# Decay matrices as exponentials of clamped differences of running log decays, and routing products inside pairs 3 to 6

**Trace summary.** How to read it: one execution, slowest core, us unless ns; L and a number is a source line. 1 busy time by engine, 2 the same in 40 slices (tenths; PEclk the granted TensorE clock), 3 DMA queues, 4 the chain that set the end, 5 groups by cost and what they waited for, 6 DMA issues and landing times.

```text
span 408.8 us, 9424 instructions
## 1 busy us (share of the span) xinstructions
PE 377.7 (92%) x2714; PEld 348.8 (85%) x2715; DVE 286.5 (70%) x533; ACT 227.0 (56%) x409; POOL 182.6 (45%) x215
## 2 busy tenths in 40 slices
PE   0899998899999999999999999979899999999883
PEld 0658887699999999999999999868789898998773
DVE  6989999668655787576975888669348856426741
ACT  6736873554456645655446765474256866525840
POOL 6413344335556666343253554024422884623471
PEclk9979999999999999999999999999999999999999
DMA  7979764344233322342456457532317995821110
GB/s 188 297 269 322 239 184 150 107 136 130 80 103 94 110 72 55 87 156 75 138 161 190 164 174 257 185 99 86 142 44 256 357 334 172 299 78 35 31 36 14
DMA packets 30516, 62.45 MB, mean 153 GB/s; under 512 B 9150, under 2 KB 20929, under 8 KB 29842
## 3 DMA queue, kind: packets, MB, share of 16 engines
q1 hardware_dynamic: 28610, 56.58, 43.7%
q0 software_dynamic: 1808, 5.31, 4.0%
q10 hardware_dynamic: 64, 0.15, 0.1%
HBM read 55.17 MB, written 5.85 MB: 149 GB/s over the span
## 4 chain that ended last, share of the span: by engine, by line
PE 72%; DMA 8%; DVE 6%; issue 5%; SPq 4%; ACT 3%; POOL 2%; DVEq 0%; POOLq 0%; ACTq 0%
PE ps L1761 7%; PE ps L1763 7%; PE ps L1762 7%; PE ps L1725 5%; PE ps L1727 5%; PE ps L1726 5%; PE ps L1945 4%; DMA wout_t<-w_out_t 3%; PE ps L1947 3%; PE ps L1946 3%; PE ps L1878 3%; PE ps L1730 3%; PE ps L1729 3%; PE ps L1880 3%; PE ps L1879 2%
## 5 line engine op out<-in xcount | busy, mean ns | idle before, releaser
L988 ACT ACTIVATE soft<-ps 128x384 f32<-128x384 f32 x64 | 31.5, 492 | 68.6 <-PE ps L1730 66.9
L1281 DVE SCALAR_TENSOR_TENSOR gsum<-ps,soft 128x384 f32<-128x384 f32 x64 | 35.6, 557 | 41.5 <-ACT soft L996 40.9
L739 POOL TENSOR_TENSOR win_lo<-win_raw,win_hi 128x256 fp32r<-128x256 f32 x32 | 27.2, 850 | 83.4 <-DVE win_hi L1266 83.0
L1761 PE MATMUL ps<-wout_hi,ghi 128*128 128x336 f32 x192 | 61.0, 318 | 0.0
L1762 PE MATMUL ps<-wout_lo,ghi 128*128 128x336 f32 x192 | 60.7, 316 | 0.0
L1763 PE MATMUL ps<-wout_hi,glo 128*128 128x336 f32 x192 | 60.6, 316 | 0.0
L1725 PE MATMUL ps<-xhi,win_hi 128*128 128x384 f32 x124 | 42.3, 341 | 1.6 <-DVE gsum L1281 1.2
L1727 PE MATMUL ps<-xhi,win_lo 128*128 128x384 f32 x124 | 41.9, 338 | 0.0
L1726 PE MATMUL ps<-xlo,win_hi 128*128 128x384 f32 x124 | 41.9, 338 | 0.0
L1945 PE MATMUL ps<-split,hthi 128*128 (+1 forms) x120 | 38.3, 319 | 3.2 <-DVE htlo L1457 2.6
L1947 PE MATMUL ps<-split,htlo 128*128 (+1 forms) x120 | 37.0, 309 | 0.0
(11 more groups left out here) (268 smaller groups left out, 968.2 us busy)
## 6 DMA issues: line engine op xcount, KB each, us to landing
e1raw<-w_e SPq DMA_DIRECT2D x24, 512.0 KB
e2raw<-w_e SPq DMA_DIRECT2D x16, 640.0 KB
win_raw<-w_in SPq DMA_DIRECT2D x32, 192.0 KB, 2.7
wout_raw<-w_out SPq DMA_DIRECT2D x32, 160.0 KB, 2.1
kq<-kq_t SPq DMA_DIRECT2D x16, 240.0 KB
wout_t<-w_out_t SPq DMA_DIRECT2D x3, 1024.0 KB, 14.2
og<-o_t SPq DMA_DIRECT2D x2, 1152.0 KB, 8.1
kr<-k_rows SPq DMA_DIRECT2D x8, 240.0 KB, 4.0
```

Of the source, the lines that this page charges most:

```text
L1281: dve.scalar_tensor_tensor(half(gsum, hf), ps[:, hf, 0:S // 2], 0.0, half(soft, hf), ALU.max, ALU.add).then_inc(g_done, 1)
L1761: pe.matmul(o, ghi[u][:, cols], wout_hi[u][:, :], start=opens, stop=False, skip_group_check=True)
```

**Old kernel.**

| | before |
|---|---|
| median of 3 runs | 411.07 us (410.04 to 412.47) |
| span of the profiled execution | 408.8 us |
| TensorE (PE) busy | 377.7 us, 92% of the span |
| VectorE (DVE) busy | 286.5 us, 70% |
| ScalarE (ACT) busy | 227.0 us, 56% |
| GpSimd (POOL) busy | 182.6 us, 45% |
| share of TensorE in the chain that ended last | 72% |
| `wout_t`, the weights of the routing products | 3 loads of 1024 KB, 14.2 us from issue to landing |

**Task.**

```python
# attention: B=2, H=8, S=768, D=40
for t in range(S):
    m_new = max(f_gate[t] + m, i_gate[t])
    f_stab = exp(f_gate[t] + m - m_new)
    i_stab = exp(i_gate[t] - m_new)
    m = m_new
    C = f_stab * C + i_stab * outer(v[t], k[t])
    n = f_stab * n + i_stab * k[t]
    y[t] = sigmoid(o_gate[t]) * (C @ q[t]) / max(abs(n @ q[t]), 1)
# dense: x is (1536, 320), hidden size 2048
h = x @ w_in
x = softplus(h) @ w_out
# experts: E=8, hidden size 1024
logits = x @ w_gate
e = argmax(logits)
out = prob[e] * sigmoid(x @ w_output_gate)[e] * (relu(x @ w1[e]) @ w2[e])
```

**Modification.** Log decays are no longer exponentiated first. VectorE makes their running sum in each chunk (`f_sum`, restarted by `f_keep`), TensorE broadcasts the sums, and the decay from key step s to query step t is the exponential of sum(t) - sum(s), held at most at 0. ScalarE takes 8 of the 12 chunks of a pair out of PSUM with Relu (`past`), VectorE the other 4 with a subtraction and a minimum (`clamp`); ScalarE then takes the exponentials in place (`decays`). The scans of `d_w` are gone. What lies above the diagonal is set to zero after the product with the scores, by GpSimd (`mask`). `f_all` and `d_all` are gone; the second broadcast is read from PSUM by VectorE, for the queries and for the carried states (`carries`, before on ScalarE). The sigmoids of the output gate move: batch 0's to the start, batch 1's before the last iteration. The routing products go in two halves, into the outputs of pairs 3 and 5, and their transposes into those of pairs 4 and 6; their loads are two of 1.5 MB. TensorE runs 16 products of zeros ahead of its first work.

```diff
 CONSTS = 18
+WARM = 16
+ROUTE_AT = (3, 5)
...
+def cast_bank(j, k):
+
+    return ((3, 4, 6), (7, 6, 4))[j][k] if j < 2 else (4, 3, 4)[k]
 
...
                 for u in range(2):
                     half_loads(b, i, u)
 
-            sp.wait_ge(wt_loaded[1], 16)
             load_rows(2)
-            sp.wait_ge(wt_loaded[2], 16)
+            load_route_half(0)
             load_kq(3)
-            sp.dma_start(og[0][:, :, :], o_t[0]).then_inc(og_loaded[0], 16)
             load_rows(3)
             load_kq(4)
+            store_pair(0)
+            load_rows(4)
+            load_kq(5)
             for u in range(2):
                 load_in(u, u)
                 load_out(u, u)
-            sp.dma_start(og[1][:, :, :], o_t[1]).then_inc(og_loaded[1], 16)
-            sp.wait_ge(w_route_done, 1)
-            for u in range(2):
-                load_route(u, u)
-            store_pair(0)
-            load_rows(4)
-            load_kq(5)
             store_pair(1)
+            load_route_half(1)
             load_rows(5)
...
+            def mask(j):
+
+                u = j % 2
+                for h in range(2):
+                    pool.wait_ge(p_done, 2 * j + h + 1)
+                    weighed = p_w[u][:, h, :].rearrange("p (c t) -> p c t", t=P)
+                    pool.affine_select(out=weighed, in_=weighed, compare_op=ALU.is_ge, fill=0.0,
+                                       base=0, pattern=[[0, NC], [1, P]], channel_multiplier=-1).then_inc(mask_done, 1)
 
...
             pool.wait_ge(istab_ready, 1)
             inputs(0)
-            pool.wait_ge(scan_done, 2)
             keys(0)
             inputs(1)
-            wait_queries(pool, 0)
+            mask(0)
             keys(1)
-            for j in range(1, PAIRS - 1):
-                wait_queries(pool, j)
-                keys(j + 1)
-                inputs(j + 1)
+            for j in range(PAIRS - 1):
+                if j + 2 < PAIRS:
+                    inputs(j + 2)
+                mask(j + 1)
+                if j + 2 < PAIRS:
+                    keys(j + 2)
                 if j == 5:
                     split_in(0, 0)
...
+
+            for k in range(KT):
+                open_gate(0, k)
+            act.preload_act_table_set("natural_log_exp_and_others")
+            act.wait_ge(input_step, 1)
             nc.scalar.activation(g_i[:, :], g_i[:, :], ACT.Exp).then_inc(gate_exp, 1)
-            act.wait_ge(istab_turned, 1)
-            nc.scalar.copy(istab_t[:, :, :].rearrange("p h c -> p c h"),
-                           ps[:, 7, 256:256 + NC * HEADS].rearrange("p (c h) -> p c h", h=HEADS)).then_inc(istab_ready, 1)
+            act.wait_ge(gate_step, 5)
+            nc.scalar.activation(d_row[:, :], f_sum[:, :], ACT.Exp).then_inc(d_ready, 1)
 
...
+            def past(j, k):
 
                 u = j % 2
-                act.wait_ge(cast_ready, CASTS[kind, j, k])
-                if j >= 2 and kind == "f":
-                    act.wait_ge(scan_done, 2 * j - 3 if k == 0 else 2 * j - 2)
-                if j >= 2 and kind == "d":
-                    wait_queries(act, j - 2)
-                to = f_all[u][:, :, :].rearrange("p h t -> p (h t)") if kind == "f" else d_all[u][:, :]
-                n = min(FILL, (2 * S if kind == "f" else S) - k * FILL)
-                to = to[:, k * FILL:k * FILL + n]
-                nc.scalar.copy(to, ps[:, at, 0:n]).then_inc(cast_read, 1)
...
+            def decays(j, part):
+
+                if part == 0:
+                    act.wait_ge(cast_read, cast_number(j, 1))
+                else:
+                    act.wait_ge(cast_clamped, j + 1)
+                cols = (slice(0, 2 * FILL), slice(2 * FILL, 2 * S))[part]
+                weights = d_w[j % 2][:, :, :].rearrange("p h t -> p (h t)")[:, cols]
+                nc.scalar.activation(weights, weights, ACT.Exp, scale=(-1.0, 1.0)[part]).then_inc(decay_done, 1)
...
+            act.wait_ge(istab_turned, 1)
+            nc.scalar.copy(istab_t[:, :, :].rearrange("p h c -> p c h"),
+                           ps[:, 7, 256:256 + NC * HEADS].rearrange("p (c h) -> p c h", h=HEADS)).then_inc(istab_ready, 1)
+            past(0, 1)
+            decays(0, 0)
+            decays(0, 1)
             act.wait_ge(istab_ready, 1)
             gate_column(0)
             gate_column(1)
-            for n, cast in enumerate(first_casts()):
-                read_cast(*cast)
-                if n == 5:
-                    act.wait_ge(d_ready, 1)
-                    nc.scalar.copy(d_parts[0:GROWS, :], d_row[:, :]).then_inc(d_high, 1)
-                    act.preload_act_table_set("sigmoid_and_others")
-                if n == 7:
-                    carries(0)
...
-                for cast in casts_of(j)[:2]:
-                    read_cast(*cast)
-                if j == 0:
-                    early_weights()
                 if j >= 1:
+                    act.wait_ge(pv_done, j)
+                    if j - 1 in ROUTE_AT:
+                        route_half(ROUTE_AT.index(j - 1))
+                    if j - 2 in ROUTE_AT:
+                        turned_half(ROUTE_AT.index(j - 2))
+                    outputs(j - 1)
                     if j + 1 < PAIRS:
                         gate_column(j + 1)
-                    outputs(j - 1)
-                if j + 1 < PAIRS:
-                    carries(j + 1)
-                if j == 0:
-                    turned_weights()
-                for cast in casts_of(j)[2:]:
-                    read_cast(*cast)
-
-            for j, gates_opened in enumerate(([0], [1, 2], [3, 4], [5])):
+                if j + 2 < PAIRS:
+                    past(j + 2, 0)
+                    past(j + 2, 1)
+                    decays(j + 2, 0)
+                    decays(j + 2, 1)
+
+            for j in range(PAIRS - 1):
                 iteration(j)
-                for n in gates_opened:
-                    open_gate(n // KT, n % KT)
-            act.preload_act_table_set("natural_log_exp_and_others")
-            iteration(4)
             act.wait_ge(win_loaded[0], 16)
             nc.scalar.copy(win_hi[0][:, :, :], win_raw[0][:, :, :]).then_inc(win_hi_done, 1)
-            iteration(5)
-            iteration(6)
-            iteration(7)
+            act.preload_act_table_set("sigmoid_and_others")
+            for k in range(KT):
+                open_gate(1, k)
+            act.preload_act_table_set("natural_log_exp_and_others")
+            iteration(PAIRS - 1)
...
+            dve.wait_ge(gate_step, 3)
+            dve.memset(g_f[:, 0:1], 0.0).then_inc(gate_step, 1)
+            dve.wait_ge(gate_step, 4)
+            dve.wait_ge(keep_done, 1)
+            dve.tensor_tensor_scan(f_sum[:, :], f_keep[:, :], g_f[:, :], 0.0, ALU.mult, ALU.add).then_inc(gate_step, 1)
+            dve.wait_ge(gate_step, 5)
             dve.wait_ge(const_pool, 6)
-            dve.tensor_copy(first(f_start), first(g_f)).then_inc(gate_step, 1)
-            dve.wait_ge(gate_step, 5)
-            dve.memset(first(g_f), 0.0).then_inc(gate_step, 1)
+            dve.tensor_copy(f_parts[0:GROWS, :], f_sum[:, :]).then_inc(gate_step, 1)
+            low = slice(2 * HEADS, GROWS)
             dve.wait_ge(gate_step, 6)
-            dve.wait_ge(const_pool, 5)
-            dve.tensor_copy(f_parts[0:GROWS, :], g_f[:, :]).then_inc(gate_step, 1)
-            low = slice(2 * HEADS, GROWS)
-            dve.wait_ge(gate_step, 7)
-            dve.tensor_tensor(f_parts[low, :], g_f[low, :], f_parts[low, :].bitcast(F32), ALU.subtract).then_inc(f_ready, 1)
-            dve.tensor_tensor_scan(d_row[:, :], g_f[:, :], f_start[:, :], 0.0, ALU.mult, ALU.add).then_inc(d_ready, 1)
-
-            dve.wait_ge(const_pool, 2)
...
+            def carries(j):
 
                 u = j % 2
-                dve.wait_ge(cast_read, CASTS["f", j, 1 + h])
                 if j >= 2:
-                    dve.wait_ge(kw_done, 2 * j + h - 3)
-                    dve.wait_ge(p_done, 2 * j + h - 3)
-                dve.tensor_tensor_scan(d_w[u][:, h, :], f_all[u][:, h, :], ident6[:, :, :].rearrange("p c t -> p (c t)"),
-                                       0.0, ALU.mult, ALU.add).then_inc(scan_done, 1)
+                    dve.wait_ge(state_done, j - 1)
+                else:
+                    dve.wait_ge(carry_zeroed, 2)
+                ends = ps[:, 3, :].rearrange("p (c t) -> p c t", t=P)[:, 1:4, P - 1]
+                dve.tensor_copy(carry[u][:, :, 1:4], ends.unsqueeze(1).to_broadcast([P, V1, 3]))
+                last = ps[:, D_TAIL(j)[0], D_TAIL(j)[1] + P - 1:D_TAIL(j)[1] + P]
+                dve.tensor_copy(carry[u][:, :, 4], last.to_broadcast([P, V1])).then_inc(carry_done, 1)
+                dve.wait_ge(qd_done, j + 1)
+                dve.wait_ge(carry_done, j + 1)
+                dve.sem_inc(d_read, 1)
...
+                dve.wait_ge(d_cast, j + 1)
                 if j >= 2:
                     dve.wait_ge(pv_done, j - 1)
```

(241 more changed lines are left out.)

82 lines of the change are left out of this document (42 added, 40 removed).

**Forecast.** TensorE was taken to bound each pair, at 6.53 us. Start, routing products, end and ScalarE's extra work summed as 7 - 3.8 + 2.5 - 1, about 5 us gained before the dense stage: 406.0 us, range 402.5 to 409.5.

**Outcome.** The kernel now needs 2.7% more time.

| | before | after |
|---|---|---|
| median | 411.50 us (4 runs, 410.04 to 412.47) | 423.11 us (4 runs, 419.29 to 425.58) |
| ratio of after to before | | 1.0268, 95% interval 1.0206 to 1.0330 |
| span of the profiled execution | 408.8 us | 417.5 us |
| mean granted TensorE clock, by execution | 0.979 to 0.999 in the runs beside the experiments | 0.947 to 0.968 |
| TensorE / ScalarE / VectorE busy | 377.7 / 227.0 / 286.5 us | 386.8 / 235.5 / 274.2 us |

A forecast was written before the change was run, and what follows sets the result against it.

The forecast's parts named there:

- TensorE bounds a pair at 6.53 us, and the rest fits beside it: In each pair: TensorE full, 6.4 to 6.5 us again; ScalarE's about 5 us, VectorE's about 4.5 us and GpSimd's masks fit.
- The end gains 2.5 us from lighter VectorE work and loses 1 to table loads and sigmoids on ScalarE: Last pairs: normalised tiles about 2.5 us earlier; two table loads and three sigmoids before the last pair take back about 1.
- The start gains 7 us, with pair 0's outputs at 23.5 us: Start: without the routing products there, pair 0's outputs start at about 23.5 us, not 30.59 us, 7 us gained.
- The routing products cost 3.8 us inside the pairs: Pairs 3 to 6: the routing products and their transposes cost about 3.8 us of TensorE.
- The dense and expert stages keep their length: After the attention: the dense and expert stages should take as long as before, no gain or loss.
- The strongest way to the other side: In the pairs: a longer hand-over makes a 7.5 us loop, costing 7 us over seven pairs, ending at 413 us; slower 0.07.

The follow-up runs named there:

- the side work moved: The changed kernel with VectorE's normaliser operations and first output-gate product put ahead of the clamp in the iterations of pairs 5 and 6; 416.89 us, ratio 1.0154.

**Why the prediction was wrong.**

**The main cause.** I forecast 406.0 us, 5 us less, and 423.11 us came, 11.6 us more. The change makes TensorE wait for VectorE's scan of the carried states, which stands behind other VectorE work, and TensorE's clock falls to half behind the longest of these waits. The trace lists 7.0 us of such waits; products of zeros put into the two long ones kept the clock at 1.00 there and gave back 5.1 us; and with VectorE's order alone changed (normaliser and gate product ahead of the clamp, the scan ahead of both) the ratio to the kernel before went from 1.0268 to 1.0070, which is 8.1 us (0.0198 of 411.5 us) of the 11.6. A shortage of VectorE is not the cause: its busy time fell by 12.3 us.

**Step by step.**

- *TensorE bounds a pair at 6.53 us, and the rest fits beside it.* The first half was right, and its work in a pair did stay the same: with the scan moved forward a pair took 6.46 us. The step that failed is the second half. I added up each engine's work in a pair (5 us on ScalarE, 4.5 us on VectorE; the timeline of a pair adds up to 4.9 and 5.0 us) and saw it fit into 6.5 us. But the order ties them: last third of the broadcast in the middle of the outputs, clamp 1.13 us, scan 0.57 us, next broadcast, and this chain ends 0.55 us after TensorE's own work. A pair took 7.05 us.
- *The end gains 2.5 us from lighter VectorE work and loses 1 to table loads and sigmoids on ScalarE.* This failed worst. I counted what VectorE no longer had to do between the last pairs, not where its side work stood. The normaliser (0.42, 0.80 and 0.45 us) now stood between clamp and scan at pair 6, and the small steps and the gate product (1.11 us) at pair 7: waits of 2.15 and 2.63 us, and half clock from 64 to 70 us and from 77 to 83 us. The 24 passes of scores behind each took 2.93 us for 1.61 us. The table loads and sigmoids (76.1 to 81.0 us) held nothing up: ScalarE then idled for 4.64 us, waiting for TensorE. The kernel before had at most 1.5 us of listed waiting at one place in this stretch, and kept its clock. That a wait of 2 us costs as much again in slow products stood in no term of my sum.
- *The start gains 7 us, with pair 0's outputs at 23.5 us.* The sign was right and the size was not: 3.3 us in the profiled run (27.27 us for 30.59), and 1.1 to 1.5 us in the traces of four variants of the changed kernel (29.1 to 29.5 us). The clock is part of it, since TensorE is in this chain. Pair 0's scores took 2.93 us and not the 1.61 us of full clock, and in the four variants, whose half clock lasted to 31 us or beyond and not to 22.5 us, the outputs came some 2 us later. How much full clock would have given is not measured: no run had it there. Another part is seen in the gate chain: VectorE's first addition on the gates took 2.33 us, where it took 0.95 us before, while GpSimd's subtraction ran beside it, an operation the change moved there. The Trainium skill, Advanced Engine Details and Errata, GPSIMD Details, has the two engines share a read and a write interface, in conflict when a VectorE instruction has two inputs in SBUF; this addition has two, and the trace agrees. What else stands there is the serial chain of pair 1: its last third of the broadcast was made at 23.41 us, clamped at 23.95, exponentiated at 25.11 and used for the keys at 25.82 us.
- *The routing products cost 3.8 us inside the pairs.* Right: 1.50 and 0.44 us for a half at full clock, 3.9 us for both, and 4.7 us as they ran, part of them at half clock. With two thirds of the products left out the pair shrank by 0.87 us.
- *The dense and expert stages keep their length.* Roughly: from the dense loop on 322.9 us, before 326.3 us. Of the 3.3 us less, 1.9 us are waits of TensorE for the loads of tokens (1.6 and 0.3 us) that the kernel before has and this one hasn't.
- *The strongest way to the other side* was a loop of 7.5 us in a pair, through the reads, the exponential, the product and the mask, to end at 413 us. I gave 0.07 to the kernel being slower in any way. A loop there was, but another and shorter one, 7.05 us through the clamp and the scan, and what made the loss large was side work inside it and the clock.

**What stays open.** About 3 us of the loss remain with the best order tried. The routing products' 3.9 us inside the pairs and a wait of 3.13 us for ScalarE in the last pair are there to explain them, against the earlier start; that they do was worked out from the trace, and no run removed them. The cost of the slow products at the start is open too. So is why runs of one kernel differ beyond their clock: with a single product of zeros at the start, runs at a mean clock of 0.980, 0.980 and 0.981 took 420.10, 423.55 and 423.99 us, where the changed kernel's at 0.968 took 419.29 us.

**What to carry to other kernels.**

When the pairs of a pipeline fill one engine, a lighter second engine gains nothing, and its order can still cost: for each wait of the full engine, follow what the other does between its last input and that release, and put only what must be there between them. Short chores in an in-order queue (a normaliser, one product of a later stage) belong behind the release, and behind the loads that they need, as the run shows in which they were asked for too early. An idle stretch on TensorE can cost its length again: here two of them were 4.8 us of waiting, and the slow products behind them cost some 5 us more. That is no fixed price, as in another run the clock fell later and for half as long behind a wait of the same 2.63 us.

**What the runs showed of the hardware.**

- Idle stretches of 0.55 us in each pair left the clock at 1.00 for over 30 us. Behind waits of 2.15 and 2.63 us in the changed kernel, and of 3.67 us with the side work moved, it was at 0.50, the lower of its two levels (1.2 GHz of 2.4), for about 7 us. With the waits filled by products of zeros it stayed at 1.00. The Trainium skill, TensorE: Matmul & The Clock Gate, Part 1, has activity release the throttle and an idle TensorE fall back to 1.2 GHz; the trace agrees for these waits. The length of a wait alone doesn't settle it. With one early product of zeros a wait of 2.63 us was followed by full speed first and then by about 3.5 us of half clock, and with the waits filled as well the clock was at 0.57 from 26 to 30 us, around idle stretches of 0.93 and 0.67 us that the changed kernel passed at 1.00.
- At the start the clock column is not to be trusted: it reads 1.00 until the first change that it shows, and the lengths of the products say otherwise. This is the kernel before (column 1.00 until about 18.5 us):

```profile
11.18 2.90 PE L1593 MATMUL ps<-f_parts,pick 128*128 128x256 f32 x12 [0.24 <-DVE f_parts L1168]
...
14.00 2.13 PE L1606 MATMUL ps<-kq 40*128 40x128 f32 x24
...
17.55 0.73 PE L1593 MATMUL ps<-f_parts,pick 128*128 128x256 f32 x4
...
27.46 1.61 PE L1606 MATMUL ps<-kq 40*128 40x128 f32 x24
```

Its first 12 passes took 0.24 us each and four later ones 0.18 us, its first scores 2.13 us and later ones 1.61 us. So every kernel here worked slowly at first, whatever the column says, and the mean clocks leave that out.

- Products of zeros ahead of the first work did not help. With 28 of them the later ones ran fast (16 took 4.85 us, 28 took 6.30 us), but TensorE then idled for 2.6 us, with 16 of them for 3.8 us or more, and the clock was at 0.50 from some point between 10 and 14 us on, in two traces until about 22 us and in four until 31 us or beyond. With one such product the work up to 21.7 us had the lengths of half clock as well, and pair 0's outputs started no later (27.16 us; 28.29 us with the waits filled).
- The clock differs between runs of one kernel: the changed one had a mean of 0.968, 0.956, 0.952 and 0.947, and took 419.29, 421.90, 424.31 and 425.58 us, in the same order. One profiled execution, the quickest, showed less of the loss (8.7 us) than the median (11.6 us).
